# Three-part MoE kernel: the last layer's fourth second-half product moved behind the next pair's first slice, with waits, weight sums and stores re-placed

### What is the reference?

```python
def reference(**kwargs):
    ...
    attn_out = _attn_ref(**attn_kwargs)            # B, H, S, D = 4, 8, 768, 48
    x = attn_out.transpose(0, 2, 1, 3).reshape(B * S, H * D)   # 3072 tokens x 384
    x = _moe_ref(x=x, **moe_kwargs)                # 8 experts, 384 -> 1024 -> 384, ReLU
    return _moe2_ref(x=x, **moe2_kwargs)

def _moe2_ref(x, w_gate, w_val, w_out):            # 384 -> 1536 -> 384
    g = x @ w_gate
    silu = g * (1.0 / (1.0 + np.exp(-g)))
    val = x @ w_val
    return (silu * val @ w_out).astype(np.float32)
```

### What does the change do?

- Order: a list `SLICES` gives the order of all slices; the fourth quarter of pair u-1 now stands behind gate slice 0 of pair u (for the last pair it stays at the end). The split of its weights moves along on ScalarE (`hi_out`) and GpSimd (`lo_out`), and gate slice 1's weights are split behind it.
- Weight sums: `combine` for a slice is issued one slice earlier on GpSimd, and `add_e` stands between `lo_comb` and `lo_gates`.
- Output tiles of the odd tile: ScalarE copies all four in gate slice 1, behind `silu1`, and GpSimd issues one store in each of the slices 2 to 5, in place of two in each of 0 and 1.
- Waits: the first quarter waited for four readers of the banks before its first matmul; now each of its four tiles waits for the reader of its own bank. VectorE makes `v0` from PSUM before it multiplies `v1` by `silu1`. `act1_hi` waits for the three first quarters, and for the fourth only from slice 9 on.

```diff
@@ -435,12 +435,27 @@
             return 4 * u + {XT1: 1, XT3: 2, XT2: 3, XT4: 4}[n] if n in (XT1, XT2, XT3, XT4) else 0
 
 
+        SLICES = []
+        for pair in range(UNITS):
+            for f in range(FC2):
+                SLICES.append(("gate", pair, f))
+                if pair and f == 0:
+                    SLICES.append(("out", pair - 1, OUTS - 1))
+            SLICES += [("out", pair, n) for n in range(OUTS - 1)]
+        SLICES.append(("out", UNITS - 1, OUTS - 1))
+
+        def gate_at(u, f):
+            return SLICES.index(("gate", u, f))
+
+        def out_at(u, n):
+            return SLICES.index(("out", u, n))
+
         def is_gate(s):
-            return s % SLICES < FC2
+            return SLICES[s][0] == "gate"
 
         def gate_number(s):
 
-            return s // SLICES * FC2 + s % SLICES
+            return sum(is_gate(n) for n in range(s))
 
         def hi_due(s):
 
...
@@ -731,6 +747,7 @@
             lo_comb(0)
             lo_gates(0)
             lo_wo(0)
+            combine(1)
 
             def store_out(m, t):
                 pool.wait_ge(out_copied, BT * m + t + 1)
...
@@ -741,32 +758,41 @@
 
             for u in range(UNITS):
                 for f in range(FC2):
-                    s = SLICES * u + f
-                    if f + 1 < FC2:
-                        combine(s + 1)
-                        lo_comb(s + 1)
-                        lo_gates(s + 1)
-                        add_e(FC2 * u + f)
-                        lo_wo(s + 1)
+                    i = FC2 * u + f
+                    if u and f == 0:
+                        lo_out(out_at(u - 1, OUTS - 1))
+                        add_e(i)
+                        combine(gate_at(u, 1))
+                        lo_comb(gate_at(u, 1))
+                        lo_gates(gate_at(u, 1))
+                        lo_wo(gate_at(u, 1))
+                        combine(gate_at(u, 2))
+                    elif f + 1 < FC2:
+                        lo_comb(gate_at(u, f + 1))
+                        add_e(i)
+                        lo_gates(gate_at(u, f + 1))
+                        lo_wo(gate_at(u, f + 1))
+                        if f + 2 < FC2:
+                            combine(gate_at(u, f + 2))
                     else:
-                        add_e(FC2 * u + f)
-                        lo_out(s + 1)
-                    if u and f < 2:
-                        for t in range(2 * f, 2 * f + 2):
-                            store_out(2 * u - 1, t)
-                s = SLICES * u + FC2
+                        add_e(i)
+                        lo_out(out_at(u, 0))
+                    if u and f in (2, 3, 4, 5):
+                        store_out(2 * u - 1, f - 2)
                 if not u:
                     pool.wait_ge(tokens_in, 16)
-                lo_out(s + 1)
-                lo_out(s + 2)
+                lo_out(out_at(u, 1))
+                lo_out(out_at(u, 2))
+                more = u + 1 < UNITS
+                if more:
+                    combine(gate_at(u + 1, 0))
                 for t in range(BT):
                     store_out(2 * u, t)
-                lo_out(s + 3)
-                if u + 1 < UNITS:
-                    combine(s + 4)
-                    lo_comb(s + 4)
-                    lo_gates(s + 4)
-                    lo_wo(s + 4)
+                if more:
+                    lo_comb(gate_at(u + 1, 0))
+                    lo_gates(gate_at(u + 1, 0))
+                    lo_wo(gate_at(u + 1, 0))
+            lo_out(out_at(UNITS - 1, OUTS - 1))
             for t in range(BT):
                 store_out(NB - 1, t)
 
...
@@ -1091,13 +1117,13 @@
                 wait(dve, act1_hi_made, i)
                 wait(dve, act1_lo_made, i)
                 dve.tensor_tensor(v1[:], s_d, u3[:], ALU.add).then_inc(v1_made, 1)
-                dve.wait_ge(v1_made, i + 1)
-                dve.wait_ge(silu1_made, i + 1)
-                dve.tensor_tensor(v1[:], v1[:], silu1[:], ALU.mult).then_inc(act1_made, 1)
                 dve.wait_ge(gv_mm, STEPS_GV * i + 8)
                 wait(dve, act0_hi_made, i)
                 wait(dve, act0_lo_made, i)
                 dve.tensor_tensor(v0[:], s_b, a_snap[:], ALU.add).then_inc(v0_made, 1)
+                dve.wait_ge(v1_made, i + 1)
+                dve.wait_ge(silu1_made, i + 1)
+                dve.tensor_tensor(v1[:], v1[:], silu1[:], ALU.mult).then_inc(act1_made, 1)
                 dve.wait_ge(v0_made, i + 1)
                 dve.wait_ge(silu0_made, i + 1)
                 dve.tensor_tensor(v0[:], v0[:], silu0[:], ALU.mult).then_inc(act0_made, 1)
...
@@ -1275,67 +1301,68 @@
 
             def gate_val_steps(u, f):
                 i = u * FC2 + f
-                s = SLICES * u + f
-                more = f + 1 < FC2
+                back = u and f == 0
                 if f == 0:
                     act_e.wait_ge(xc_lo_made, 9 * (u + 1))
                 act_e.wait_ge(gv_mm, STEPS_GV * i + 1)
                 wait(act_e, v0_made, i)
                 act_e.copy(a_snap[:], tile_bank(u, A_)[:]).then_inc(a_snapped, 1)
-                if u and f == 0:
-                    for t in range(2):
-                        out_tile(2 * u - 1, t)
-                if more:
-                    hi_comb(s + 1)
                 act_e.wait_ge(gv_mm, STEPS_GV * i + 3)
                 wait(act_e, e_made, i)
                 act_e.copy(c_snap[:], tile_bank(u, C_)[:]).then_inc(c_snapped, 1)
-                if more:
-                    hi_gates(s + 1)
+                if back:
+                    hi_out(out_at(u - 1, OUTS - 1))
+                elif f + 1 < FC2:
+                    hi_comb(gate_at(u, f + 1))
+                    hi_gates(gate_at(u, f + 1))
                 else:
-                    hi_out(s + 1)
+                    hi_out(out_at(u, 0))
                 act_e.wait_ge(gv_mm, STEPS_GV * i + 4)
                 wait(act_e, act0_made, i)
                 act_e.activation(silu0[:], tile_bank(u, A_)[:], ACT.Silu).then_inc(silu0_made, 1)
-                if more:
-                    hi_wo(s + 1)
-                if u and f == 0:
-                    for t in range(2, BT):
-                        out_tile(2 * u - 1, t)
+                if f + 1 < FC2 and not back:
+                    hi_wo(gate_at(u, f + 1))
                 act_e.wait_ge(g1_made, i + 1)
                 wait(act_e, act1_made, i)
                 act_e.activation(silu1[:], g1[:], ACT.Silu).then_inc(silu1_made, 1)
+                if u and f == 1:
+                    for t in range(BT):
+                        out_tile(2 * u - 1, t)
                 act_e.wait_ge(act1_made, i + 1)
-                wait(act_e, out1_tiles, BT * u)
+                wait(act_e, out1_mm, (OUTS - 1) * u)
+                if f >= FC2 - OPS:
+                    wait(act_e, out1_tiles, BT * u)
                 act_e.copy(act1_hi[:, f, :], v1[:]).then_inc(act1_hi_made, 1)
                 act_e.wait_ge(act0_made, i + 1)
                 wait(act_e, out0_mm, i - 1)
                 act_e.copy(act0_hi[:, f % 2, :], v0[:]).then_inc(act0_hi_made, 1)
+                if back:
+                    hi_comb(gate_at(u, 1))
+                    hi_gates(gate_at(u, 1))
+                    hi_wo(gate_at(u, 1))
 
             act_e.wait_ge(down_mm, FC1 * (end + 1))
             for u in range(UNITS):
                 for f in range(FC2):
                     gate_val_steps(u, f)
-                s = SLICES * u + FC2
                 more = u + 1 < UNITS
-                hi_out(s + 1)
+                hi_out(out_at(u, 1))
                 if more:
                     if u == 0:
                         act_e.wait_ge(y_copied_act, (KC - 1) * (end + 1))
                         act_e.wait_ge(y_copied_dve, end + 1)
                     for n in range(5):
                         x_high(u + 1, n)
-                hi_out(s + 2)
+                hi_out(out_at(u, 2))
                 for t in range(BT):
                     out_tile(2 * u, t)
                 if more:
                     for n in range(5, 9):
                         x_high(u + 1, n)
-                hi_out(s + 3)
-                if more:
-                    hi_comb(s + 4)
-                    hi_gates(s + 4)
-                    hi_wo(s + 4)
+                    hi_comb(gate_at(u + 1, 0))
+                    hi_gates(gate_at(u + 1, 0))
+                    hi_wo(gate_at(u + 1, 0))
+            hi_out(out_at(UNITS - 1, OUTS - 1))
             for t in range(BT):
                 out_tile(NB - 1, t)
 
...
@@ -1576,7 +1603,7 @@
             def first_half_out(u, f):
                 i = u * FC2 + f
                 pe.wait_ge(act0_lo_made, i + 1)
-                pe.wait_ge(f_split, SLICES * u + f + 1)
+                pe.wait_ge(f_split, gate_at(u, f) + 1)
                 if f == 0:
                     if u == 0:
                         pe.wait_ge(y_copied_act, (KC - 1) * (end + 1))
...
@@ -1590,23 +1617,20 @@
                 mm.then_inc(out0_mm, 1)
 
```

(39 more changed lines are left out.)

### What did one profiled run look like?

The page is one execution under the profiler, slowest core; times in us unless marked ns, Lnnn a source line. Parts: engine busy times, 40 slices in busy tenths (PEclk is TensorE's granted clock), DMA queues, the critical chain, the costliest instruction groups (busy, mean ns, idle before and its releaser), DMA issues.

```text
span 830.3 us, 17821 instructions
## 1 busy us (share of the span) xinstructions
PE 800.3 (96%) x6420; PEld 723.7 (87%) x6420; DVE 446.8 (54%) x770; ACT 383.6 (46%) x749; POOL 553.0 (67%) x497
## 2 busy tenths in 40 slices
PE   6999998989999999999999999989999998999996
PEld 6888887989999999999888889868888996888896
DVE  7787887412222222245766668157666815766630
ACT  1555544134434444446555555345555534555531
POOL 5888776035555544565887855888876588887654
PEclk9999999899999999999999999999999999999999
DMA  8886672546546655541221122322221232122211
GB/s 192 185 184 144 151 161 80 168 129 176 137 133 187 163 140 144 150 118 30 64 80 58 58 58 80 102 95 72 73 58 57 65 118 96 59 75 67 58 39 66
DMA packets 166381, 88.56 MB, mean 107 GB/s; under 512 B 87589, under 2 KB 164005, under 8 KB 166309
## 3 DMA queue, kind: packets, MB, share of 16 engines
q1 hardware_dynamic: 163016, 77.83, 36.2%
q0 software_dynamic: 3072, 9.45, 3.0%
q10 hardware_dynamic: 221, 0.32, 0.1%
HBM read 72.99 MB, written 14.59 MB: 105 GB/s over the span
## 4 chain that ended last, share of the span: by engine, by line
PE 80%; POOL 6%; issue 5%; DVE 3%; DMA 2%; ACT 1%; SPq 1%; POOLq 0%; ACTq 0%; DVEq 0%
PE bank L1471 8%; PE bank L1473 8%; PE bank L1472 8%; PE s_banks L1471 4%; PE s_banks L1472 4%; PE s_banks L1473 4%; PE y_banks L1529 4%; PE y_banks L1531 4%; PE y_banks L1530 4%; PE bank L1529 3%; PE bank L1530 3%; PE bank L1531 3%; PE s_banks L1412 3%; PE y_banks L1447 3%; PE s_banks L1529 2%
## 5 line engine op out<-in xcount | busy, mean ns | idle before, releaser
L646 POOL TENSOR_TENSOR w_lo<-raw,w_hi 128x768 fp32r<-128x768 f32 x64 | 118.2, 1846 | 120.6 <-ACT w_hi L1140 117.8
L1025 DVE SCALAR_TENSOR_TENSOR h_lo<-bank,h_hi 128x416 fp32r<-128x416 f32 x64 | 37.9, 591 | 143.5 <-ACT h_hi L1203 143.5
L1203 ACT ACTIVATE h_hi<-bank 128x416 fp32r<-128x416 f32 x64 | 33.1, 518 | 131.1 <-PE bank L1473 131.1
L709 POOL TENSOR_TENSOR wg_lo<-comb,wg_hi 128x512 fp32r<-128x512 f32 x36 | 46.6, 1296 | 48.1 <-ACT wg_hi L1225 48.1
L1529 PE MATMUL y_banks<-xc,wg_hi 128*128 128x512 f32 x168 | 66.3, 395 | 2.7 <-ACT c_snap L1292 1.6
L1471 PE MATMUL bank<-xT_hi,w_hi 128*128 (+1 forms) x192 | 68.1, 355 | 0.0
L1473 PE MATMUL bank<-xT_hi,w_lo 128*128 (+1 forms) x192 | 68.0, 354 | 0.0
L1472 PE MATMUL bank<-xT_lo,w_hi 128*128 (+1 forms) x192 | 67.6, 352 | 0.0
L1531 PE MATMUL y_banks<-xc,wg_lo 128*128 128x512 f32 x168 | 66.0, 393 | 0.0
L1530 PE MATMUL y_banks<-xc,wg_hi 128*128 128x512 f32 x168 | 65.9, 392 | 0.0
L720 POOL TENSOR_TENSOR u<-u,c_snap 128x512 f32<-128x512 f32 x36 | 46.7, 1298 | 22.5 <-DVE u L1084 22.4
(11 more groups left out here) (259 smaller groups left out, 2348.7 us busy)
## 6 DMA issues: line engine op xcount, KB each, us to landing
raw<-in_moe_w_dram SPq DMA_DIRECT2D x128, 192.0 KB, 2.9
raw_f<-in_moe_w_val_dram SPq DMA_DIRECT2D x36, 192.0 KB, 2.6
raw_f<-in_moe_w_gate_dram SPq DMA_DIRECT2D x36, 192.0 KB, 2.8
raw_f<-in_moe_w_out_dram SPq DMA_DIRECT2D x36, 192.0 KB, 3.1
raw_f<-in_moe_w_out_dram SPq DMA_DIRECT2D x12, 576.0 KB, 3.9
x_sorted<-zeros SPq DMA_DIRECT2D x8, 625.6 KB
k_in<-in_k_dram SPq DMA_DIRECT2D x24, 192.0 KB
r_in<-in_r_dram SPq DMA_DIRECT2D x24, 192.0 KB
```

The costliest lines, as they stand in the source:

```text
L646: pool.tensor_tensor(w_lo[:, f, :], raw[:, f % RAW, 0:WC], w_hi[:, f, :].bitcast(F32), ALU.subtract).then_inc(w_split, 1)
L709: pool.tensor_tensor(wg_lo[s % 2][:, GATES * P:WG], flat(comb[:]), wg_hi[s % 2][:, GATES * P:WG].bitcast(F32), ALU.subtract).then_inc(f_lo ...
L1025: dve.scalar_tensor_tensor(h_lo[:, f % 4, :], bank[f % 2][:, 0:W], 0.0, h_hi[:, f % 4, :].bitcast(F32), ALU.max, ALU.subtract).then_inc(h_ ...
```

### How long did it take before?

| what | value |
|---|---|
| time, median of 3 runs | 831.63 us (831.37 to 833.26) |
| the profiled execution's own time | 832.15 us |
| its span in the profile | 830.3 us |
| PE (TensorE matmul) busy | 800.3 us, 96% |
| PEld (weight load) busy | 723.7 us, 87% |
| POOL (GpSimd) busy | 553.0 us, 67% |
| DVE (VectorE) busy | 446.8 us, 54% |
| ACT (ScalarE) busy | 383.6 us, 46% |
| share of PE on the chain that ended last | 80% (POOL 6%, issue 5%, DVE 3%) |

### What was expected?

TensorE was taken to set the last layer's time, with only its holes to win: 1.7 us from bank waits plus 3.0 us from two pair changes, 4.7 us in sum, giving 827.0 us, range 824.0 to 830.6 us.

### What happened to the run time?

The edit cost 0.71% of the run time.

The changed kernel takes 837.94 us against 833.08 us for the kernel before, measured in turns on the same chip: a ratio of 1.0071 (95% interval 1.0051 to 1.0090), so it is slower by 0.7%. The ratio is worked out over all executions and can differ a little from the quotient of the two medians. Single executions of either kernel spread over some 6 us, and in the profiles of this study the last layer, which alone differs, begins anywhere from 384 to 391 us.

A forecast was written before the change was run, and what follows sets the result against it.

The forecast's parts named there:

- 1.5 us less: At each of the two pair changes: about 1.5 us won net of new waits, 3 us for two.
- the 36 matmuls as slack: Between slices 0 and 1 of the next pair: the moved quarter puts 36 matmuls there, about 6 us.
- a new wait of 1 us at slice 1's weights: Ahead of slice 1: its weights start their split only after slice 0's activations, a new wait of about 1 us.
- up to 1 us at the output copies: End of slice 1: the first tile's output waits for four output copies, up to 1 us more.
- The bank waits: Start of each pair's first quarter: one wait for each bank wins all 1.7 us waited over three pairs.
- The loss at a pair change: Behind each of two pair changes: holes and missing matmuls in three stretches lose 3.3 us, with GpSimd on the chain.
- The strongest way to the other side: Around the moved quarter: GpSimd and ScalarE splits and add run late, holding slice 1; 5 us per change, about 833.5 us.

### Why was the prediction wrong?

The prediction was 827.0 us (824.0 to 830.6), 4.7 us faster than the 831.63 us from which it counted; the kernel took 837.94 us, against 833.08 us for the kernel before in the same comparison, 4.9 us slower.

**The main cause.** The fourth quarter of a pair's second output tile, 36 matmuls, moved from ahead of the next pair's first gate slice (slice 0) to behind it. This took away the 6.3 us of TensorE work under which GpSimd had issued the four stores of the pair's first output tile and split slice 0's weights. The split came 2.6 us too late at both pair changes, and TensorE stood idle. With the quarter alone put back, the last layer took 436.39 us where the changed kernel's takes 441.19 and the kernel before's 436.12: 4.8 of the 5.1 us. With the quarter left moved and only those stores issued behind the split, it took 435.51 us, and the time was 833.24 us. By the profile each pair change took 1.4 and 2.6 us more than before, where the prediction had 1.5 us less.

**The step that failed.** The prediction counted the 36 matmuls as slack added between slices 0 and 1 and did not ask from where they were taken. It looked at what stands behind slice 0, and priced that nearly right: a new wait of 1 us at slice 1's weights (0.71 and 0.28 us in the profile) and up to 1 us at the output copies (0.95 us at both). Ahead of slice 0 it priced nothing. The profile before had the number: the split of that slice's weights ended at 530.22 us, and TensorE came at 531.11 us. A reserve of 0.9 us can't pay for 6.3 us less TensorE work, of which only the 2.7 us of the moved split leave GpSimd's queue: 6.3 - 2.7 - 0.9 = 2.7 us, and the gap measured 2.56.

**The clock.** The gap costs more than its length where the granted clock falls behind it. In the changed kernel's profile that happened at one of two changes: the clock was 0.50 from 678 to 680 us, slice 0 took 9.33 us in place of 7.81, and the whole change 1.14 us more than the other. With the gaps lengthened by 1.47 us each the clock fell behind both; the change where it had stayed up grew by 3.3 us, the other by 1.3 us. This was not in the sum. The Trainium skill says on the page "TensorE: Matmul & The Clock Gate", under "What's actually happening", that a gate sets the array's clock by how busy it has been and that when it switches varies from one run of a kernel to the next. Here two equal gaps within one execution had different outcomes, which agrees in kind. Whether the outcome varies between executions of this kernel is not shown, since one execution of each kernel was profiled.

**The bank waits.** The prediction counted as won all 1.7 us that TensorE waited for the PSUM banks at the start of each pair's first quarter. These three waits of 0.55 us did end. But with that part alone on the kernel before, two of three were given back in full (the following three quarters took 19.63 us, not 18.85, waiting for GpSimd's split), and the time did not move (ratio 1.0001). VectorE's new order (`v0` made from PSUM ahead of v1's product), which the prediction gave no price, is worth more: alone on the kernel before it removed the same waits and shortened the last layer by 2.8 us (ratio 0.9971).

**The loss at a pair change.** It was put at 3.3 us. By the stage times it is 17.86 - 15.2 us in the first two slices and 8.64 - 7.5 us in the third, 3.8 us. That GpSimd's stores set this pace was right: spreading the second tile's stores alone won 2.2 us at each change, and 1.3 us were lost again in each pair, in slices 5 and 6 above all. That the moved quarter would win the rest was not: with the helpers' orders mended in both, the change took 45.2 us with the quarter moved and 45.5 us without.

**What was not priced at all.** The addition placed ahead of the gates' split, with the weight sum's high part behind c_snap, lengthens the slices and the first pair's start; with these two placings put back in the changed kernel the first pair was 1.0 us and the later slices 0.9 us per pair shorter, 2.8 us together. They cost this only together with VectorE's new order: with that order put back and the placings kept, the first pair was 1.0 us shorter too, and the slices without a store were as short as before.

**The strongest way to the other side** that the prediction named, work on GpSimd and ScalarE around the moved quarter running late, at 5 us for each change and about 833.5 us, is close to what happened in kind, GpSimd being late for TensorE. It sought the delay behind slice 0 and not ahead of it, and its 833.5 us, 1.9 us slower, was short of the measured 4.9 us.

### What carries over to other kernels?

When TensorE work moves from one place to another, draw up the slack of every helper engine at the place it leaves as well as at the place it reaches: the end of the helper's last needed instruction against the start of the matmul that needs it, in the profile before. Then change the helper's order in the same edit, with deferrable work (stores) behind the splits that the next matmul needs. And count a wait as won only if no other engine sets the pace just behind it: here 0.8 us was won three times and kept once, in the last pair.

With the orders of GpSimd, ScalarE and VectorE mended, the kernel with the quarter moved (826.09 us, ratio 0.9929) and the one with the quarter unmoved (824.21 us, ratio 0.9905) both beat the kernel before and the changed one. Their last layers are within 0.6 us of each other and the intervals of their ratios overlap, so the reorder itself was worth nothing that these runs can tell.

### What did the runs show of the hardware?

- The granted clock fell to its lower level (0.50 to 0.58 in stretches of 2 us) behind TensorE gaps of 2.56 to 2.59 us in three of four cases (two in the changed kernel, two with the addition and the weight sum's high part put back), and behind gaps of 3.3 and 4.0 us in all four; slice 0 then took 9.2 to 10.5 us in place of 7.7 to 7.8. In the profile of the kernel with only the stores moved, whose longest gap is 1.34 us, no stretch of 4 us from 400 us to 820 us shows a clock below 1.00. No gap between 1.34 and 2.56 us was run.
- A VectorE product whose operands are all in SBUF can slow when GpSimd works beside it: v1 times silu1 took 0.71 us on average before and 1.24 us after, over the nine slices from 400 to 490 us, for the same instruction. The rows, before and after (us busy in total, mean ns, idle before):

```profile
L1096 DVE TENSOR_TENSOR v<-v,silu 128x512 f32<-128x512 f32 x9 | 6.4, 711 | 0.3
```

```profile
L1126 DVE TENSOR_TENSOR v<-v,silu 128x512 f32<-128x512 f32 x9 | 11.2, 1243 | 0.0
```

  In the changed kernel the product behind it, v0 times silu0, took 0.68 us in the six slices where GpSimd did nothing beside it and 0.94 to 0.96 us in the other 30. Yet in the kernel before the same product took 0.69 us also in 26 slices beside GpSimd's weight sums. What decides it is not shown.

  I had expected the slow product of v1 to cost time in every slice. With VectorE's order alone it was not slow (0.80 us on average). With that order put back in the changed kernel it took 1.34 us on average, and the slices without a store were at 7.51 and 7.70 us all the same.
- In the changed kernel an indirect store holds GpSimd for 0.98 us and 0.30 us pass before the next, so four take 5.1 us, half of a slice's 9.7 us; in the kernel before single stores took up to 1.49 us. In a queue that also makes weights for TensorE this is not free.
